# Layer-2 input sums on GpSimd in place of VectorE, and one pair of casts later, in a retention and two-layer mixture-of-experts kernel

**Profile.** How to read it: one execution, slowest core, us unless ns; L and a number is a source line. 1 busy time by engine, 2 the same in 40 slices (tenths; PEclk the granted TensorE clock), 3 DMA queues, 4 the chain that set the end, 5 groups by cost and what they waited for, 6 DMA issues and landing times.

```text
span 1608.1 us, 21351 instructions
## 1 busy us (share of the span) xinstructions
PE 1592.0 (99%) x8248; PEld 1425.2 (89%) x8248; DVE 905.6 (56%) x1501; ACT 449.3 (28%) x848; POOL 77.8 (5%) x74
## 2 busy tenths in 40 slices
PE   9999999999999999999999999999999999999999
PEld 8889988988998898889889888988898889889988
DVE  6846675465464455554554645558546455545553
ACT  2423222232232133122222322334323223213321
POOL 4810000000000000000000000002000000000000
PEclk9999999999999999999999999999999999999999
DMA  9411010010110110100100101101001011011011
GB/s 197 88 53 28 26 53 27 27 53 1 53 53 0 52 52 0 52 26 26 52 19 33 52 0 53 53 1 53 22 32 53 1 53 53 0 52 39 14 37 69
DMA packets 67163, 64.64 MB, mean 40 GB/s; under 512 B 40608, under 2 KB 40736, under 8 KB 67104
## 3 DMA queue, kind: packets, MB, share of 16 engines
q1 hardware_dynamic: 54336, 61.08, 12.0%
q10 hardware_dynamic: 12768, 2.73, 0.9%
HBM read 60.67 MB, written 3.15 MB: 40 GB/s over the span
## 4 chain that ended last, share of the span: by engine, by line
PE 96%; DVE 2%; DMA 1%; SPq 1%; issue 1%; ACT 0%; POOL 0%; DVEq 0%; ACTq 0%
PE bank L1047 16%; PE bank L1046 16%; PE bank L1045 16%; PE bank L1024 14%; PE bank L1028 14%; PE bank L1026 14%; PE bank L914 1%; PE bank L942 1%; DVE w_lo L588 1%; PE bank L933 0%; PE bank L927 0%; DVE x_lo L588 0%; DMA q_in<-in_q 0%; DMA w_raw<-in_moe_w 0%; PE bank L903 0%
## 5 line engine op out<-in xcount | busy, mean ns | idle before, releaser
L1024 PE MATMUL bank<-x_hi,w_hi 128*128 128x384 f32 x1344 | 450.1, 335 | 6.2 <-DVE ups L702 4.0
L1045 PE MATMUL bank<-w_hi,h_hi 128*128 128x512 f32 x1152 | 454.3, 394 | 0.0
L1047 PE MATMUL bank<-w_hi,h_lo 128*128 128x512 f32 x1152 | 454.1, 394 | 0.0
L1046 PE MATMUL bank<-w_lo,h_hi 128*128 128x512 f32 x1152 | 453.9, 394 | 0.0
L1028 PE MATMUL bank<-x_hi,w_lo 128*128 128x384 f32 x1344 | 449.9, 335 | 0.0
L1026 PE MATMUL bank<-x_lo,w_hi 128*128 128x384 f32 x1344 | 449.5, 334 | 0.0
L774 DVE SCALAR_TENSOR_TENSOR acc<-bank,gate,acc 128x512 f32<-128x512 f32 x252 | 189.0, 750 | 391.8 <-PE bank L1047 391.8
L469 ACT COPY ups<-bank 128x384 f32<-128x384 f32 x288 | 138.6, 481 | 927.2 <-PE bank L1028 927.2
L702 DVE TENSOR_TENSOR ups<-bank,ups 128x384 f32<-128x384 f32 x288 | 155.3, 554 | 193.4 <-ACT ups L469 171.7
L1047 PEld LDWEIGHTS bank<-w_hi,h_lo 128*128 128x128 f32 x1152 | 215.5, 187 | 53.2
L1045 PEld LDWEIGHTS bank<-w_hi,h_hi 128*128 128x128 f32 x1152 | 215.5, 187 | 51.1
(11 more groups left out here) (84 smaller groups left out, 608.7 us busy)
## 6 DMA issues: line engine op xcount, KB each, us to landing
w_raw<-in_moe_w SPq DMA_DIRECT2D x48, 1024.0 KB, 5.0
k_in<-in_k SPq DMA_DIRECT2D x12, 256.0 KB, 3.6
q_in<-in_q SPq DMA_DIRECT2D x12, 256.0 KB, 4.6
v_in<-in_v ACTq DMA_DIRECT2D x10, 256.0 KB, 3.9
out<-acc SPq DMA_DIRECT2D x2, 768.0 KB, 4.3
out<-acc SPq DMA_DIRECT2D x6, 256.0 KB, 2.0
mask<-in_c_mask SPq DMA_DIRECT2D x1, 512.0 KB, 6.3
v_in<-in_v SPq DMA_DIRECT2D x2, 256.0 KB, 6.1
```

Source lines behind the costliest of these rows:

```text
L1024: nc.tensor.matmul(o, w1_hi[:, w, kc, fs], x_hi[:, x, kc, at], start=start and kc == 0, stop=False, skip_group_check=True)
L1045: nc.tensor.matmul(o, h_hi[:, f, b, rows], w2_hi[:, f, :], start=(n == 0), stop=False)
L1046: nc.tensor.matmul(o, h_hi[:, f, b, rows], w2_lo[:, f, :], start=False, stop=False)
L1047: last = nc.tensor.matmul(o, h_lo[:, f, b, rows], w2_hi[:, f, :], start=False, stop=(n == UC - 1))
```

**Timings so far.**

- median of 3 runs: 1611.63 us (1609.92 to 1611.64)
- the profiled execution: 1609.92 us, span 1608.1 us
- granted TensorE clock, mean: 0.999
- PE / PEld busy: 99% / 89%
- DVE / ACT / POOL busy: 56% / 28% / 5%
- L1024 matmul (`up`), mean of one; idle before all of them: 335 ns; 6.2 us
- cast of a high part from `y_dec` (L381 ACT), median: 0.62 us
- remainder from `y_dec` (L316 POOL), median: 1.29 us
- start to start of the last two adds of `down(16, 0)` (one group): 2.80 us
- pair of `x2_low` on VectorE (L588), least / most: 1.28 / 2.93 us

**Computes.**

```python
x = retention(q, k, v)                    # (1536 tokens, 512)
P = sinkhorn(exp(x @ w_gate - max))       # 8 rounds of row and column sums
for e in range(8):                        # layer 1
    out += P[:, e:e+1] * (np.maximum(x @ w1[e], 0.0) @ w2[e])
x = out
for e in range(4):                        # layer 2, F = 1024
    out2 += p[:, e:e+1] * (np.maximum(x @ w1_2[e], 0.0) @ w2_2[e])
```

**Patch.** The differences for all six slices of the layer-2 input go from VectorE (`x2_sums`, four subtractions of 128x256, one wait after the first two and one after the third) to GpSimd (`x_sums`, the function that made them for layer 1: the same four subtractions, each of the first three followed by a wait). GpSimd does them ahead of its own remainder of each slice. VectorE's remainders are placed one per token group in place of two after one group. The transposes of the third slice of each pass come after the fourth token group instead of after the third. In ScalarE's first unit the casts `y1_high` of the last layer-1 slice move from the middle of the unit to behind it. No arithmetic changes.

```diff
@@ -358,6 +358,8 @@
                 nc.gpsimd.partition_all_reduce(col_all[:, :], col_sum[:, :], P, RED.add).then_inc(col_all_ready, 1)
 
             for n in range(CH):
+                pool.wait_ge(x2_copied, 2 * n + 2)
+                x_sums(x2_y, x2_t, x2_summed)
                 pool.wait_ge(x2_hi1_ready, 2 * n + 2)
                 x_low(x2_t, X_T1, 3, n, x2_ready)
 
@@ -471,7 +473,7 @@
             def hidden_high(f, b, src):
                 nc.scalar.activation(h_hi[:, f, b, :], src, ACT.Relu).then_inc(h_hi_ready, 1)
 
-            def unit(k, p, x2=None, y1=None):
+            def unit(k, p, x2=None):
                 for half in range(2):
                     hidden_copy(k, p, 0, half, U_P1)
                 for half in range(2):
@@ -480,8 +482,6 @@
                     x2_out(x2)
                 for half in range(2):
                     hidden_copy(k, p, 3, half, U_U4)
-                if y1 is not None:
-                    y1_high(y1)
                 for half in range(2):
                     act.wait_ge(summed, sums_before(k, p) + (half + 1))
                     hidden_high(2 + half, 1, ups[:, half, U_U4, :])
@@ -503,7 +503,8 @@
                     split_w1_high(k + 1, 0)
                     split_w1_high(k + 1, 1)
 
-            unit(0, 0, y1=CH - 1)
+            unit(0, 0)
+            y1_high(CH - 1)
             logits_to_sbuf()
             unit(0, 1)
             split_w1_high(1, 0)
@@ -707,21 +708,6 @@
                 nc.vector.scalar_tensor_tensor(h_lo[:, f, b, :], src, 0.0, h_hi[:, f, b, :].bitcast(F32),
                                                ALU.max, ALU.subtract).then_inc(h_ready, 1)
 
-            def x2_sums(n):
-                def sub(o, a, b):
-                    return nc.vector.tensor_tensor(o, a, b, ALU.subtract)
-
-                y, t = x2_y, x2_t
-                dve.wait_ge(x2_copied, 2 * n + 2)
-                if n > 0:
-
-                    dve.wait_ge(x2_ready, 3 * n)
-                sub(t[:, 2:4, :], y[1][:, 2:4, :], y[1][:, 0:2, :])
-                then_wait(sub(t[:, 0:2, :], y[1][:, 0:2, :], y[0][:, 0:2, :]))
-
-                then_wait(sub(y[1][:, 0:2, :], y[1][:, 2:4, :], t[:, 0:2, :]))
-                sub(t[:, 4:6, :], y[0][:, 2:4, :], y[1][:, 0:2, :]).then_inc(x2_summed, 1)
-
             def x2_low(n, part):
                 at = slice(n * P, (n + 1) * P)
                 if part == 0:
@@ -733,8 +719,6 @@
                     x_hi[:, m:m + 2, :, at]).then_inc(x2_ready, 1)
 
             def hidden(k, p, x2=None):
-                if x2 is not None:
-                    x2_sums(x2)
                 for half in range(2):
 
                     dve.wait_ge(copied, copies_before(k, p) + (4 + half + 1))
@@ -852,27 +836,20 @@
             hidden(L1_LAST, 1, x2=0)
             for u in range(2 * CPB):
                 add_expert(L1_LAST, 1, u, gate1, E1 - 1, "add")
-                if u == 0:
-                    x2_sums(1)
-                if u == 1:
-                    x2_low(1, 0)
-                    x2_low(1, 1)
+                if u in (1, 2):
+                    x2_low(1, u - 1)
                 if u < 4:
                     split_w1_low(L1_LAST + 1, u)
-                if u == 2:
-                    x2_sums(2)
-                if u == 3:
-                    x2_low(2, 0)
-                    x2_low(2, 1)
+                if u > 3:
+                    x2_low(2, u - 4)
             split_w2(L1_LAST + 1)
             hidden(L1_LAST + 1, 0, x2=3)
             for u in range(2 * CPB):
                 add_expert(L1_LAST + 1, 0, u, gate2, 0, "first")
-                if u in (0, 2):
-                    x2_sums(4 + u // 2)
-                if u in (1, 3):
-                    x2_low(4 + u // 2, 0)
-                    x2_low(4 + u // 2, 1)
+                if u in (1, 2):
+                    x2_low(4, u - 1)
+                if u > 3:
+                    x2_low(5, u - 4)
             w1_sums(L1_LAST + 2)
             hidden(L1_LAST + 1, 1)
             down(L1_LAST + 1, 1, gate2, 0, "first", split_next=True)
@@ -1049,7 +1026,7 @@
                     last.then_inc(down_done, 1)
                     if x2 is not None and u == 0:
                         transpose_x2(x2 + 1)
-                    if x2 is not None and u == 2:
+                    if x2 is not None and u == CPB:
                         transpose_x2(x2 + 2)
 
             def unit(k):
```

**Outcome.** Slower: a run takes 0.64% more time than it did.

| | before | after |
|---|---|---|
| median | 1611.64 us (4 runs, 1609.92 to 1612.4) | 1622.31 us (4 runs, 1618.86 to 1623.87) |
| ratio | | 1.0064, 95% interval 1.0047 to 1.0083 |
| span of the profiled execution | 1608.1 us | 1621.6 us |
| granted TensorE clock, mean | 0.999 | 0.995 |
| DVE / POOL busy | 905.6 / 77.8 us | 894.8 / 96.7 us |

A forecast was written before the change was run, and what follows sets the result against it. TensorE was taken to bound the kernel, idling only where an operand comes late. Terms of 6.7, 1.5, 2.3 and 0.1 us made about 10.6 us of loss, giving 1622.2 us, between 1618 and 1625.5.

The forecast's parts named there:

- the logits chain: First joint, layer 1's gate logits: casts behind ScalarE's first unit, then GpSimd remainders, end at 103.3 against 96.65; 6.7 us new idle.
- the gap before layer 2: Wait before layer 2's first unit, 2.3 us: remainders through GpSimd's longer chain; nothing gained, at most half a microsecond lost.
- the second pass of layer 2: Last third of layer-2 input: slower GpSimd subtractions and later transposes end the last remainder at 1136.5 against 1134.2; 2.3 us idle.
- the earlier 4.0 us wait stays: Before the logits: TensorE's 4.0 us wait, for VectorE behind a weight load, was to remain.
- a second one: At the logits: a second fall of TensorE to half speed, about 1.5 us, after the earlier fall of about ten matmuls.
- the sum: All joints together: 6.7 + 1.5 + 2.3 + 0.1, about 10.6 us of loss.
- The strongest way to no loss: ScalarE casts while waiting anyway, logits start as before, freed VectorE closes the gap: 1609.5 us; chances 0.02 faster, 0.03 same.
- the freed VectorE closes the 2.3 us gap: Before layer 2's first unit: the no-loss case's second half, VectorE relieved of subtractions removes the 2.3 us wait.

**Why the prediction was right, and where its terms were not.**

The forecast was 1622.2 us for a measured 1622.31 us. Direction, places and the logits chain were right, but three terms were mis-sized: 8.2 us for the logits where 5.7 were measured, 0.1 us for the gap before layer 2 where it was 3.7, and 2.3 us for the second pass of layer 2 where it was 4.1. In the profiled executions these errors sum to 2.9 us too little; the medians happen to lie 2.8 us closer together than those two executions. That the forecast met the median within 0.1 us is luck.

**The main cause** is that operands reach TensorE later at three joints, each followed by matmuls at half clock. Moving the two casts alone cost 5.5 us (1617.12 us against 1611.64); with them put back alone the changed kernel took 1617.35 us, so the layer-2 part costs 5.8 us. With unused matmuls in the three waits, so that TensorE never idled long, the clock stayed at full speed and the changed kernel took 1617.28 us, so its median holds 5.0 us of half-speed matmuls. The later operands are 8.2 us by the idle times of the two profiled executions. By these figures the 10.7 us are 8.2 and 5.0 less about 2.5 us of half speed that the kernel before had too. This 2.5 us is an estimate: its profiled execution, the shortest, shows ten such matmuls, 1.5 us, and no run filled its waits.

**The logits wait: mechanism right, size too large.** The prediction followed the chain from ScalarE's last rectification through casts and remainders, and put the logits 6.7 us later and 8.2 us with the clock. They came 4.2 us later and everything behind them 5.7 us. The step that failed was "the earlier 4.0 us wait stays". VectorE's two casts of the second weight fell from 3.80 to 1.30 us, since GpSimd no longer made remainders beside them. TensorE's earlier wait fell to 1.5 us, and the whole unit ran 2.5 us earlier. With that wait the old fall of the clock went too, so there was one fall, of 14 matmuls, and not a second one beside the first ten. Holding GpSimd back in the kernel before, and nothing else, gave the same 1.30 us casts and 1608.31 us, 3.2 us less than before. The Trainium skill, SBUF — State Buffer, section "Who interferes with whom", says that a cast can take the port pair that VectorE shares with GpSimd and that whichever engine comes second is blocked outright; the trace agrees as far as 3.80 against 1.30 us goes, and each slow cast ended 0.55 us behind the end of a GpSimd remainder (88.45 and 90.72 us behind 87.90 and 90.17), but no run here shows which port it is.

**The gap before layer 2: a term of 0.1 us that was 3.7 us.** The prediction let GpSimd's chain end at 1099.7 to 1100.4, against a start at 1099.94; it did not show the working of these ends. It gave the four GpSimd subtractions 3.1 us, their price beside nothing that slows them. Beside VectorE's remainders of weights and activations they took 4.58 us, and VectorE's own remainder before them took 2.19 us where an undisturbed one takes 0.68, which held up ScalarE's copy. The idle time grew from 2.3 to 3.4 us, 1.1 us, not at most a half. About 2.6 us more was clock: 12 matmuls and 8 transposes behind the wait ran at half speed in the profiled execution, none behind the 2.3 us of before. This part comes and goes: with the transposes back, none was slow behind 3.4 us, and in the kernel before with GpSimd held back the clock fell behind the same 2.25 us. With the subtractions back on VectorE that idle time was 1.9 us and the kernel took 1618.71 us.

**The second pass of layer 2: idle time right, its cause in part, the clock left out.** 2.3 us were forecast and 2.25 measured. The forecast chain, GpSimd's, ended 0.6 us before the one that set the time: VectorE's last remainder, now behind the last add, which took 1.49 us beside GpSimd's. With the transposes back after the earlier group (1618.94 us), and with the subtractions back on VectorE, GpSimd was through before it, it took 0.68 us, and the idle time was 1.4 us. Eleven half-speed matmuls, 1.6 us, followed in the profiled execution, and the sum had none for them.

**The strongest way to no loss** was that ScalarE would do the moved casts in its idle time. It did them in program order: the casts began at 97.00, right behind the last rectification, though ScalarE had been idle for 5.1 us before 91.01. The other half, that the freed VectorE closes the 2.3 us gap, failed because GpSimd's chain now ended the wait.

**The sizes together**, for the two profiled executions, which are 13.5 us apart: 5.7 at the logits, 3.7 before layer 2, 4.1 in its second pass. By medians it is 10.7 us, because the half-speed stretches do not come in every execution: the changed kernel's took 1618.86 us at a mean clock of 0.998 and 1623.87 us at 0.994. Of the 2.8 us between, 1.7 lie in the kernel before (profiled at 1609.92 us, median 1611.64) and 1.1 in the changed one (1623.43 and 1622.31).

**What to carry to other kernels.**

When work moves between engines, follow each joint to the last engine that releases TensorE: 10.8 us less work on VectorE gained nothing. Its last add before layer 2 came 1.4 us sooner against the rest, as forecast, but GpSimd's chain ended the wait 1.1 us later than before. Do not price a GpSimd or VectorE operation by its quiet duration if the other of the two works beside it: look in the trace for the same pair side by side. Look for the credit too, where the move takes a neighbour away. In an in-order queue, put the work that TensorE waits for ahead of what waits for TensorE.

**What the runs showed of the hardware.**

- VectorE's two casts of 128x1024 took 3.80 us together beside GpSimd's remainders and 1.30 us without them; its remainder of 128x512 took 2.19 and 1.49 us beside GpSimd's and 0.68 us without. GpSimd's four subtractions of 128x256 took 3.2 us in four slices, where VectorE made no remainder before the last of them, and 4.50 and 4.58 us in the two where VectorE made remainders beside the earlier ones.
- TensorE's granted clock fell from 2.4 to 1.2 GHz behind idle times of 1.9, 2.25, 3.4, 4.0 and 7.4 us. It stayed at 2.4 GHz behind 1.4 us in two profiled executions. Behind 2.25 to 2.27 us it stayed in two and fell in three, and behind 3.4 us it fell in two and stayed in one. So no single length of a wait decides it here.
- Behind the same wait of 7.4 us, 14, 12, 11 and 17 matmuls were slow in the profiled executions of four kernels. The Trainium skill, TensorE: Matmul & The Clock Gate, section "What's actually happening", calls the number of slow matmuls at a kernel's start run-variable, and the trace agrees for waits in the middle: executions of the changed kernel lay 5.0 us apart.
- With TensorE kept busy through the waits, six executions lay within 0.3 us of each other.
